# Attention steps gathered in one row in front of the w_in product, with their transposes in the score banks

## The diff under test

Scores, transposes and values of the attention steps stand in one row in front of `hidden(i)`: transposes of step s go with the scores of step s + 1, values with those of s + 2. Transposes from step 17 on go to the free columns of the score banks. The warming products on zeros are two in place of four at the start. The values of steps 0 and 1 are loaded from ScalarE's queue. In rows 0 to 2 the orders of exponential, sum and copies differ. At the end `star_hidden(0)` stands in front of `down(NI - 2)`, the last `star_down` runs in two halves of 256 columns, and the ranking of the experts' table stands behind the last results.

```diff
-WARM = (4, 1)
+WARM = (2, 1)
 SCORE_AT = {FIRST + 1 + k: 1 + k * (FB - 4) // (STEPS - FIRST - 2) for k in range(STEPS - FIRST - 1)}
-SCORE_AT.update({STEPS + k: FB - 1 + k for k in range(FIRST)})
-SCORE_AT.update({STEPS + FIRST + k: 2 * FB - 1 + k * FB // (STEPS - FIRST) for k in range(STEPS - FIRST)})
-TURN_AT = {s: at + 1 for s, at in SCORE_AT.items()}
 SCORE_AT[FIRST + 1] = 0
+SCORE_AT.update({STEPS + k: FB - 2 + k for k in range(FIRST)})
+SCORE_AT.update({STEPS + FIRST + k: 2 * FB - 2 + k * FB // (STEPS - FIRST) for k in range(STEPS - FIRST)})
 SCORE_OF = {at: s for s, at in SCORE_AT.items()}
-TURN_AT[FIRST] = 1
+LAST_SCORE = max(SCORE_OF)
+TURN_AT = {s: SCORE_AT.get(s + 1, LAST_SCORE + 1) for s in SCORE_AT}
+VALUE_AT = {s: SCORE_AT.get(s + 2, LAST_SCORE + 2 - (NS - 1 - s)) for s in SCORE_AT}
+VALUE_AT[NS - 2], VALUE_AT[NS - 1] = LAST_SCORE + 1, LAST_SCORE + 2
+VALUE_AT[FIRST], VALUE_AT[FIRST + 1] = 1, 2
...
-STAR_X_AT = {LAST + 8: 0, LAST + 13: 1, LAST + 15: 2}
+STAR_X_AT = {LAST + 8: 0, LAST + 10: 1, LAST + 13: 2}
...
+    def turn_dst(s, h, k, w):
+        if s > FIRST:
+            return sc_even[0:w, h, KP + k * QT:KP + (k + 1) * QT]
...
+    def star_bank(j, c):
+        return y_bank[1][:] if c.start else (sc_odd[:, 0, :], turned[:], y_bank[2][:])[j]
+    def star_cols(j):
+        return [slice(0, DM)] if j < CE - 1 else [slice(0, DM // 2), slice(DM // 2, DM)]
...
         queries_keys(3)
-        values(0)
-        values(1)
         queries_keys(4)
...
         def turn(s):
-            if s >= 2:
-                if s <= FIRST:
-                    pe.wait_ge(pt_ready, s - 1)
-                else:
-                    pe.wait_ge(xlo_ready, s)
+            if 2 <= s <= FIRST:
+                pe.wait_ge(pt_ready, s - 1)
...
         def values(s):
+            elif s > FIRST:
+                pe.wait_ge(xlo_ready, s)
...
+        def bank_taken(i):
+            pe.wait_ge(max_ready, scored_by(i) + 1)
+            pe.wait_ge(pt_ready, turned_by(i) + 1)
+
         for i in range(NI):
-            if i in SCORE_OF:
-                if tail_slot(i - 1):
-                    tail_taken(*tail_slot(i - 1))
+            if i == 2:
                 scores(SCORE_OF[i])
-            if i in TURN_OF and i != 1:
                 turn(TURN_OF[i])
-            if i == 2:
-                values(TURN_OF[i])
+            elif i in SCORE_OF or i in TURN_OF:
+                if i:
+                    bank_taken(i - 1)
+                for b in range(max(i - 2, 0), i):
+                    if tail_slot(b):
+                        tail_taken(*tail_slot(b))
+                if i in TURN_OF:
+                    turn(TURN_OF[i])
+                if i in SCORE_OF:
+                    scores(SCORE_OF[i])
+            if i in VALUE_OF and i != 1:
+                values(VALUE_OF[i])
             hidden(i)
             if i == 0:
                 turn(FIRST)
-            if i in TURN_OF and i != 2:
-                values(TURN_OF[i])
+            if i == 1:
+                values(FIRST)
...
             if tail_slot(i):
-                if i in SCORE_OF:
-                    scores_taken(pe, SCORE_OF[i])
+                bank_taken(i)
                 tail(*tail_slot(i))
             if i >= LAG:
                 down(i - LAG)
+        star_hidden(0)
         down(NI - 2)
-        star_hidden(0)
         star_hidden(1)
...
         def out_of_psum(s):
+            if s > FIRST:
+                if s == TURN_OF[2]:
+                    act.wait_ge(s_ready, SCORE_OF[2] + 1)
+                else:
+                    act.wait_ge(max_ready, scored_by(TURN_AT[s]) + 1)
+                src = sc_even[0:w, :, KP:KP + n * QT]
...
+        for s in range(2):
+            nc.scalar.dma_start(vs[:, s, 0:P], ah[s][:, QK:QK + P]).then_inc(v_in[s], 16)
...
             if i == 0:
-                out_of_psum(FIRST)
+                exponent(SCORE_OF[i])
...
             if i == 0:
-                exponent(SCORE_OF[i])
+                sum_eps(SCORE_OF[i])
+                out_of_psum(FIRST)
...
-        star_results(2)
+        star_results(2, 0)
+        star_results(2, 1)
+        route_ranks(ALL - 1)
         tail_out(ALL - 1, 11)
```

## The computation

```python
scores = scale * np.matmul(q, k.transpose(0, 1, 3, 2))        # 2 x 8 heads, 768 x 768, head 64
scores = np.where(is_sink | in_window, scores, -1e9)           # 4 sinks, window 128
a = np.exp(scores - scores.max(-1, keepdims=True))
a = a / (a.sum(-1, keepdims=True) + 1e-9)
x = (a @ v), heads joined                                      # 1536 x 512

h = x @ w_in                                                   # 512 -> 2048
P = a0 + a1 * h + a2 * h**2 + a3 * h**3
Q = 1 + |b0| * |h| + |b1| * h**2
x2 = (P / (Q + 1e-6)) @ w_out                                  # 2048 -> 512

logits = x2 @ w_gate                                           # 8 experts, capacity 384
e, p = argmax(logits), softmax(logits)[e]
out = p * (relu(x2 @ w1[e]) @ w2[e])                           # rows over the capacity are 0
```

## Baseline

| | |
|---|---|
| time before, median of three (range) | 438.62 us (438.53 to 439.47) |
| the profiled execution, its span | 439.39 us, 437.6 us |
| TensorE (PE) busy | 424.8 us, 97% |
| VectorE (DVE), ScalarE (ACT), GpSimd (POOL) busy | 79%, 65%, 60% |
| chain that ended last | PE 82%, DVE 8%, issue 3%, POOL 2%, ACT 2% |
| row maximum of one head (DVE) | 389 ns mean |
| copy of one step's transposes out of PSUM (ACT, a piece of the chain at 42.96 us) | 0.54 us |
| scaling of one expert result tile (DVE, a piece of the chain at 425.96 us) | 0.75 us |

### Profiler output for the unedited kernel

How to read it: one execution, slowest core, us unless ns; L and a number is a source line. 1 busy time by engine, 2 the same in 40 slices (tenths; PEclk the granted TensorE clock), 3 DMA queues, 4 the chain that set the end, 5 groups by cost and what they waited for, 6 DMA issues and landing times.

```text
span 437.6 us, 8452 instructions
## 1 busy us (share of the span) xinstructions
PE 424.8 (97%) x2690; PEld 341.7 (78%) x2691; DVE 346.3 (79%) x996; ACT 286.2 (65%) x740; POOL 263.6 (60%) x297
## 2 busy tenths in 40 slices
PE   8998999999999999999999999999999999999994
PEld 5666878777887777777777787877888888879873
DVE  3777987997887979899878869999877789863454
ACT  6997776777766766767777766656586576663300
POOL 6996678787876534544554534554589766468301
PEclk9999899999999999999999999999999999999999
DMA  7994235932123111112212212000163100003001
GB/s 217 355 311 137 66 98 163 326 98 67 48 63 113 51 60 48 40 57 60 59 40 91 57 32 71 12 1 1 49 207 132 48 23 3 1 25 122 0 25 50
DMA packets 30077, 37.52 MB, mean 86 GB/s; under 512 B 3536, under 2 KB 21968, under 8 KB 30032
## 3 DMA queue, kind: packets, MB, share of 16 engines
q1 hardware_dynamic: 29552, 35.39, 25.3%
q0 software_dynamic: 480, 1.57, 1.1%
HBM read 29.87 MB, written 7.08 MB: 84 GB/s over the span
## 4 chain that ended last, share of the span: by engine, by line
PE 82%; DVE 8%; issue 3%; POOL 2%; ACT 2%; SPq 1%; DMA 1%; POOLq 0%; DVEq 0%
PE sc_odd L789 30%; PE y L789 29%; PE sc_even L789 11%; PE turned L789 6%; PE turned L828 5%; PE sc_even L895 1%; DMA qk_spare<-ah 1%; DVE h_num L1459 1%; DVE h_num L1457 1%; DVE prob L1413 1%; DVE h_num L1449 1%; PE y L828 1%; DVE sc_odd L1443 1%; DVE h_den L1440 1%; ACT h_num L1215 1%
## 5 line engine op out<-in xcount | busy, mean ns | idle before, releaser
L668 POOL TENSOR_SCALAR h_den<-h_inv,coef 128x384 f32<-128x384 f32 x64 | 48.5, 758 | 128.2 <-ACT h_inv L1208 127.8
L789 PE MATMUL sc_odd<-x_hi,w_hi 128*128 128x384 f32 x256 | 90.9, 355 | 0.3 <-issue 0.3
L789 PE MATMUL sc_odd<-x_hi,w_lo 128*128 128x384 f32 x256 | 86.6, 338 | 0.0
L789 PE MATMUL sc_odd<-x_lo,w_hi 128*128 128x384 f32 x256 | 86.4, 337 | 0.0
L789 PE MATMUL y<-w_hi,g_hi 128*128 128x512 f32 x192 | 80.0, 417 | 0.9 <-POOL g_lo L676 0.9
L789 PE MATMUL y<-w_lo,g_hi 128*128 128x512 f32 x192 | 75.4, 393 | 0.0
L789 PE MATMUL y<-w_hi,g_lo 128*128 128x512 f32 x192 | 75.3, 392 | 0.0
L671 POOL TENSOR_TENSOR h_den<-h_den,h_inv 128x384 f32<-128x384 f32 x64 | 68.4, 1068 | 5.3
L676 POOL TENSOR_TENSOR g_lo<-h_num,g_hi 128x384 fp32r<-128x384 f32 x64 | 65.7, 1026 | 4.2 <-ACT g_hi L1225 4.2
L1197 ACT ACTIVATE h_inv<-h_den,coef 128x384 f32<-128x384 f32 x64 | 39.5, 616 | 42.1 <-POOL h_den L671 41.7
L1147 ACT ACTIVATE prob<-prob,neg_max 112x244 f32<-112x244 f32 (+1 forms) x112 | 53.1, 478 | 15.0 <-DVE neg_max L1392 14.9
(11 more groups left out here) (242 smaller groups left out, 821.5 us busy)
## 6 DMA issues: line engine op xcount, KB each, us to landing
qk<-ah SPq DMA_DIRECT2D x40, 178.0 KB, 2.4
stage<-wh SPq DMA_DIRECT2D x26, 256.0 KB, 3.4
vs<-ah SPq DMA_DIRECT2D x48, 128.0 KB, 2.8
sw<-w SPq DMA_DIRECT2D x16, 256.0 KB, 2.7
result<-zeros SPq DMA_DIRECT2D x1, 3072.0 KB, 13.7
x_dram<-x2s SPq DMA_DIRECT2D x12, 256.0 KB, 2.3
spare<-wh SPq DMA_DIRECT2D x6, 256.0 KB, 4.5
qk_spare<-ah SPq DMA_DIRECT2D x8, 178.0 KB, 4.3
```

The lines of the kernel that those rows point to most:

```text
L668: nc.gpsimd.tensor_scalar(h_den[:, s], u, coef[:, AB + 1:AB + 2], coef[:, AB:AB + 1], ALU.mult, ALU.add).then_inc(lin_ready, 1)
L789: return nc.tensor.matmul(dst, lhsT, rhs, start=start, stop=stop)
```

## Measured

Run time went up by 1.4%.

The kernel after takes 445.30 us, median of four (445.05 to 445.57), against 439.05 us for the kernel before in the same comparison (first median 438.62): ratio 1.0144, 95% interval 1.0130 to 1.0157, so 1.4% slower. The profiled execution has a span of 443.2 us against 437.6. Executions of one kernel mostly fall in two groups 5 to 7 us apart, in the traces by the moment at which TensorE leaves a slow rate in the first microseconds, and a comparison leaves out those over 1.5% above the fastest of the same kernel.

What follows compares the result with a forecast made beforehand. TensorE was taken to bound the kernel, busy 97% of the span and 82% of the chain of waits. The gains summed to 9.9 us, counted as 9 after new waits, giving 429.6 us, between 426.5 and 433.0.

Steps and rivals of the forecast that it cites:

- the start: Before the loop: earlier query loads and fewer products on zeros, together put at 0.3 us of gain.
- joined places: Attention rows: 24 values places behind w_in products go, about 0.30 us each, 7.1 us; five lone front pieces, 1.0 us.
- new waits: Among TensorE, ScalarE and VectorE: expected to eat some of the 9.9 us sum, so 9 was counted.
- new front: Front of the attention rows: five rows holding a lone piece there go, about 0.2 us each, 1.0 us gained.
- two microseconds of slack: Tail places: the chain's order leaves about this much for the transposes' copy while w_in runs, making an open wait unlikely.
- Block 0: TensorE's waits for x_lo before two transposes, 1.4 us, lift; values then wait for their copy, so 0.7 us counted.
- the wait for g_lo: Near the end: the expert's product moved before the last but one w_out product should cover 0.9 us; 0.5 counted.
- the last scaling: At the end: column halves shorten this step of 0.75 us by about 0.3 us.
- The strongest case against: All 16 working tail places wait for the copy behind row maxima: 12.5 us back against 8.1, 443 us; held unlikely.

## Afterwards

### Why the prediction was wrong

The forecast was 429.6 us; the kernel took 445.3 us. The main cause of the slowdown lies in the start, which the forecast had as a small gain: with two products on zeros in place of four before the first scores, TensorE stays at its slow rate until about 21 us instead of about 6, and the first w_in product starts at 40.30 us instead of 35.01. That is 5.3 of the 5.6 us by which the spans differ (443.2 and 437.6 us).

The start alone does not explain the miss. With six zeros and so an early rise the changed kernel took 441.2 us, still above every time that the forecast allowed (426.5 to 433.0). By the profiles, of the 15.7 us between forecast and time about 5.6 lie in the start, 5.5 in the price of the joined places and 4.2 in the new waits.

**The start was named as +0.3 us of gain from fewer zeros and earlier query loads. This step failed, and by its sign.** In the trace of the changed kernel four score products of 244 columns take 1.16 us until 20 us and 0.67 us afterwards; before, they take 0.67 us from 7.3 us on. TensorE was busy for 10.00 us of the 10 from 10 to 20 us, and for 9.71 before, so the zeros looked like work to be saved; that the speed of the attention in front of the loop hung on them was not considered. Three runs settle the cause. With two zeros put into the kernel before, and nothing else, it took 443.6 us, and none of ten executions was under 442.3. With four zeros put back into the changed kernel six of ten executions took 440.6 to 440.8 us, the others 446. With six zeros all ten took 440.3 to 442.2 us. So the zeros decide the rise, with some chance left at four: the kernel before, too, has executions at 446.7 to 447.0 us, though no trace of one is kept.

The Trainium skill, "TensorE: Matmul & The Clock Gate", Part 1, says that TensorE's clock starts at half of its rate and that activity releases it. The two sets of durations agree with two rates, 1.09 us against 0.60 from the start of one such score group to the next instruction. The same part warns that the recorded clock events cannot be trusted fully; here the records fit the durations, but they begin only with the rise, so that the granted clock reads 1.00 (2.4 GHz) in the whole slow stretch.

**The joined places were counted at 7.1 + 1.0 us. They gave 2.6.** The forecast read a cost of 0.30 us for each place where a piece of values interrupts the split products: 0.19 us before it and 0.11 behind it. It read this from one place at 115.45 us, and of the 38 places in the trace this is the only one where the values start 0.36 us after the last w_in product; in the other 37 they start 0.27 us after it. So a place costs 0.10 + 0.11 = 0.21 us, and the 24 places 5.0. What the forecast left out is the front of the row: the transposes now stand ahead of the scores, and not between scores and w_in product, and there they take 0.46 us to the next start in place of 0.34 (means of 36 and 30 rows). Rows 3 to 62 of the loop, clear of the first rows, show both steps; work is their length less TensorE's idle time, from the starts in the timelines:

| kernel | work, us | idle, us |
|---|---|---|
| before | 331.2 | 2.1 |
| changed, four zeros, values put back behind the w_in product | 333.7 | 3.4 |
| changed, four zeros | 328.6 | 6.9 |

The new front costs 2.5 us of work (transposes 4.3 more, all other pieces 1.8 less) where the forecast had a gain of 1.0, and the joined values save about 5 where it had 7.1. The mechanism was right for the values, with a price from an exceptional place, and wrong in its sign for the front.

**The new waits were put at about 1 us. They are 5.1 us.** Idle time of TensorE between the first and the last w_in product rose from 3.7 to 8.8 us: transposes wait for the divided probabilities (2.2 us), tail products in three places for row maxima and the copy behind them (2.4 us), and one w_in product for 1.0 us on something that the profile does not name. VectorE's share of the chain that ended last rose from 8% to 16%. The forecast said that about two microseconds of slack while w_in runs would cover the copy; that held in most rows, but not in these three, where VectorE does routing work first: around two of them, from 190 to 213 us, the chain runs almost only through VectorE. One such place, ScalarE's copy and the tail product that waits for the bank:

```profile
199.62 0.08 DVE L1442 DVE_READ_ACCUMULATOR2_ANT neg_max<- 112x1 f32 x1
...
199.81 0.53 ACT L1207 COPY prob_t<-sc_even 128x448 f32<-128x448 f32 x1 [1.62 <-DVE neg_max L1442]
...
200.44 0.30 PE L814 MATMUL sc_even<-rhs_r,oh_slot 128*128 128x24 bf16 x6 [0.63 <-issue]
```

With the values put back behind the w_in product (and four zeros) the kernel took 441.7 us against 440.8: the joining, forecast at 7.1 us, is worth 0.9, because idle time in the loop fell from 8.8 to 5.2 us at the same time. A likely reason, not shown by a run of its own, is that shorter rows bring transposes and tails earlier while what they need does not come earlier. Two runs on the waits themselves did not give them back: with the copy ahead of the row maxima the kernel took 448.5 us, and with the addition to the row sums moved from VectorE to ScalarE 441.1. So the waits go with VectorE's place in the chain, but which operation there would have to move to free them stays open. The Trainium skill, "PSUM — Partial Sum Buffer", section "PSUM bank collisions raise a hardware error", says that two engines may not access the same partitions of one bank at once, reads included. The kernel keeps copy and maxima one behind the other; no run here tried them together.

**Block 0 and the end.** Of the 1.4 us of waits of transposes for x_lo only 0.99 lay in block 0; the other 0.37 stood at 305 us. Both went, but in block 0 the values then waited 0.76 us for their copy and the next transposes 0.93 us for the divided probabilities, so the forecast gain of 0.7 us did not come as idle time: in rows 0 to 2 it rose from 1.7 to 2.3 us. These rows are 0.57 us shorter all the same, since the kernel before loses about 1.5 us there (an estimate) to a stretch of 3.4 us at the lower clock level, granted clock 0.50, behind its waits of 0.99 and 0.62 us. The forecast did not have this. The end came as forecast: the wait for g_lo (0.9 us) is gone, the last scaling fell from 0.75 to 0.48 us, and the stretch behind the last w_in product from 53.34 to 52.17 us.

The strongest case against, 443 us by tail places that wait for the copy, named a real wait, 2.4 us of it in three tail places where 12.5 us were priced over 16, but not the cause of the loss; that its time lies near the measured one is chance.

### What to carry to other kernels

Work at the start that computes nothing may be what brings TensorE to its full rate: before taking some away, look at the durations of equal instructions in the first twenty microseconds, not at the busy share or the clock column, and compare several executions. Read the price of a place from all places of its kind, since one of them can be the exception, and ask of every piece that moves what it costs where it goes. A saving on a busy engine counts only as far as the others follow: ask which operand each following instruction then waits for.

### What the runs showed of the hardware that was not expected

TensorE kept its slow rate through 10 us of gapless fp32 products (10.00 us busy of 10, 52 instructions), where the kernel before, with four zeros at the start, ran 102 instructions in the same 10 us. The same program can do either: with four zeros executions of the changed kernel took 440.6 to 440.8 or 446.0 to 446.1 us. With six, the first scores at 4.94 us were already fast, 0.45 us in place of 0.72.

In all eight traces the first clock record, at the full level, begins where the durations change:

| kernel and zeros before the first scores | first clock record, us | first w_in product, us | this execution, us |
|---|---|---|---|
| before, four | 5.96 | 35.01 | 439.39 |
| before, two | 22.96 | 40.92 | 445.58 |
| changed, two | 20.72 | 40.30 | 445.05 |
| changed, four | 21.12 | 40.70 | 446.02 |
| changed, four, values behind the w_in product | 24.27 | 42.08 | 448.53 |
| changed, four, copy ahead of the maxima | 6.16 | 35.65 | 449.07 |
| changed, four, sums on ScalarE | 6.17 | 35.44 | 441.28 |
| changed, six | 4.37 | 35.48 | 440.61 |

The slow rate has the durations of the lower level of the clock. The same eight products of values are listed with 1.01 us in the kernel before at 43.55 us, where the granted clock is 0.50 (1.2 GHz), with 1.01 us in the slow start of the kernel before with two zeros, and with 0.60 us at the full level:

```profile
19.41 1.01 PE L789 MATMUL y<-prob_t,vs 128*64 128x112 f32 x8
```

```profile
14.98 0.60 PE L789 MATMUL y<-prob_t,vs 128*64 128x112 f32 x8
```

Two executions with four zeros, of the changed kernel and of the one with the sums on ScalarE, agree in TensorE's starts to 0.01 us up to 6.11 us; in one the full rate comes at 21.12 us, in the other at 6.17.
